# Attention: the next heads' q and k turns, their projections and the second output move in another order

## What was changed

Turn of half 0 of a head's q and k moves from step 0 of the head before it to step 5 of the head before that; half 1 moves from step 1 to step 0, and the two projections from steps 2 and 3 to steps 1 and 2. On TensorE all of them now stand behind the tile's transposes (before, three of the four stood ahead of them). The moves by ScalarE and VectorE follow: the half-1 copy, its subtraction and the two comparisons into `bits` now stand behind pt_hi and pt_lo of their step. Half 0 of head 1 is turned and moved ahead of the loop. The DMA waits count accordingly. On ScalarE the output move of step 3 (the second of a head) stands ahead of the step's exponential; that of step 0 stays behind it. No instruction is added or left out but for the extra waits.

```diff
--- before.py
+++ after.py
@@ -276,8 +276,8 @@
         def chunks_before(h):
 
             if not isinstance(h, int):
-                return h * 5 + 3
-            return 4 if h == 0 else h * 5 + 3 - (4 if h == HEADS else 0)
+                return h * 5 + 4
+            return 5 if h == 0 else h * 5 + 4 - max(h - (HEADS - 2), 0) - (3 if h == HEADS else 0)
 
         def live(i, s, lag, count, per=1):
 
@@ -299,6 +299,10 @@
         def has_next(i, j):
 
             return not isinstance(i, int) or i * 2 + j + 1 < HEADS
+
+        def has_second(i, j):
+
+            return not isinstance(i, int) or i * 2 + j + 2 < HEADS
 
         def has_last(i, j):
 
@@ -352,11 +356,11 @@
 
             def place_next(j, h):
 
-                sp.wait_ge(prep_moved, chunks_before(h) + 2)
+                sp.wait_ge(prep_moved, chunks_before(h) + 1)
                 place_keys(1 - j)
                 sp.wait_ge(v_split, h + 1)
                 load_v(h + 1)
-                sp.wait_ge(prep_moved, chunks_before(h) + 4)
+                sp.wait_ge(prep_moved, chunks_before(h) + 3)
                 place_bits(1 - j, h + 1)
 
             def loads(i, w, c):
@@ -622,12 +626,6 @@
                             mm(to, qk_lo[j][:, u * P:(u + 1) * P], key_hi[j][:, cols], start=True, stop=False)
                             last = mm(to, qk_hi[j][:, u * P:(u + 1) * P], key_lo[j][:, cols], start=False, stop=True)
                         last.then_inc(scored, 1)
-                    if u == 1 and has_next(i, j):
-                        pe.wait_ge(prep_moved, chunks_before(h) + u)
-                        turn_qk(u, ps_p)
-                    if u in (2, 3) and has_next(i, j):
-                        pe.wait_ge(prep_moved, chunks_before(h) + u)
-                        project(1 - j, u - 2, ps_p)
                     if live(i, s, 2, UNITS):
                         for half in range(2):
                             if not (isinstance(i, int) and n < 3):
@@ -637,9 +635,15 @@
                                 last = nc.tensor.transpose(ps_t[:, half, t * P:(t + 1) * P], probs[:, (s - 2) % 4, kt * P:(kt + 1) * P], ident[:])
                             last.then_inc(turned, 1)
                     if u == 0 and has_next(i, j):
-                        pe.wait_ge(raw_qk_in, (h + 2) * 32)
                         pe.wait_ge(prep_moved, chunks_before(h))
-                        turn_qk(u, ps_p)
+                        turn_qk(1, ps_p)
+                    if u in (1, 2) and has_next(i, j):
+                        pe.wait_ge(prep_moved, chunks_before(h) + u)
+                        project(1 - j, u - 1, ps_p)
+                    if u == QT - 1 and has_second(i, j):
+                        pe.wait_ge(raw_qk_in, (h + 3) * 32)
+                        pe.wait_ge(prep_moved, chunks_before(h) + (4 if has_last(i, j) else 3))
+                        turn_qk(0, ps_p)
                     if live(i, s, 5, 2 * HEADS, 3) and (s - 5) % 3 < 2:
                         g, part = (s - 5) // 3, (s - 5) % 3
                         G = i * 4 + g
@@ -655,7 +659,7 @@
                         if part == 1:
                             last.then_inc(weighted, 1)
                     if u == FINISH_AT and has_last(i, j):
-                        pe.wait_ge(prep_moved, chunks_before(h) + (4 if has_next(i, j) else 0))
+                        pe.wait_ge(prep_moved, chunks_before(h) + (3 if has_next(i, j) else 0))
                         finish_head(h - 1)
 
             pe.wait_ge(made, 3)
@@ -666,6 +670,8 @@
             for half in range(2):
                 pe.wait_ge(prep_moved, 2)
                 project(0, half, ps_t[:, half])
+            pe.wait_ge(raw_qk_in, 64)
+            turn_qk(0, ps_p)
             pe.wait_ge(made, 5)
             pe.wait_ge(gates_in, 32)
             pairs(pe, body)
@@ -854,6 +860,14 @@
                 act.wait_ge(qk_turned, h * 2 + half + 1)
                 a(qk_hi[j][:, half * HW:(half + 1) * HW], bank[:, 0:HW], ACT.Copy).then_inc(qk_hi_moved, 1)
 
+            def move_out(i, s):
+                g = (s - 6) // 3
+                G = i * 4 + g
+                act.wait_ge(weighted, G + 1)
+                if g % 2 == 0 and not (isinstance(i, int) and i == 0 and g == 0):
+                    act.wait_ge(finished, i * 2 + g // 2)
+                a(o_sb[:, g % 2 * HW:(g % 2 + 1) * HW], ps_o[:, 0:HW], ACT.Copy).then_inc(o_moved, 1)
+
             def body(i):
                 first = isinstance(i, int) and i == 0
                 for s in slots_of(i):
@@ -863,8 +877,6 @@
                     if isinstance(i, int) and i == PAIRS - 1 and s == 0:
                         act.wait_ge(prep_moved, chunks_before(H + 1))
                         act.dma_start(x_token_rows[:, 0:QT], x_rows[:, 0:QT, 0:DM]).then_inc(x_stored, 16)
-                    if u == 1 and has_next(i, j):
-                        move_qk(1 - j, h + 1, u, ps_p)
                     if live(i, s, 2, UNITS):
                         gb, uu = (s - 2) // 3 % 2, (s - 2) % 3
                         if uu == 0 and not (first and s < 8):
@@ -874,7 +886,11 @@
                             a(pt_hi[gb][:, half * HALF:(half + 1) * HALF, uu * P:(uu + 1) * P],
                               ps_t[:, half, 0:HW].rearrange("p (t c) -> p t c", c=P), ACT.Copy).then_inc(hi_moved, 1)
                     if u == 0 and has_next(i, j):
-                        move_qk(1 - j, h + 1, u, ps_p)
+                        move_qk(1 - j, h + 1, 1, ps_p)
+                    if u == QT - 1 and has_second(i, j):
+                        move_qk(j, h + 2, 0, ps_p)
+                    if live(i, s, 6, 2 * HEADS, 3) and u == 3:
+                        move_out(i, s)
                     if live(i, s, 0, UNITS):
                         c = slice(s % 4, s % 4 + 1)
                         act.wait_ge(bias_ready, n + 1)
@@ -882,13 +898,8 @@
                             act.wait_ge(turned, n * 2 - 6)
                         a(probs[:, s % 4].rearrange("p (h c) -> p h c", h=2), ps_s[:, 2 * (s % 2):2 * (s % 2) + 2, 0:HW], ACT.Exp,
                           bias=stats[:, 2, c], scale=stats[:, 1, c], accum_out=sums[:, j, u:u + 1]).then_inc(exp_done, 1)
-                    if live(i, s, 6, 2 * HEADS, 3) and (s - 6) % 3 == 0:
-                        g = (s - 6) // 3
-                        G = i * 4 + g
-                        act.wait_ge(weighted, G + 1)
-                        if g % 2 == 0 and not (first and g == 0):
-                            act.wait_ge(finished, i * 2 + g // 2)
-                        a(o_sb[:, g % 2 * HW:(g % 2 + 1) * HW], ps_o[:, 0:HW], ACT.Copy).then_inc(o_moved, 1)
+                    if live(i, s, 6, 2 * HEADS, 3) and u == 0:
+                        move_out(i, s)
 
             move_qk(0, 0, 0, ps_p)
             move_qk(0, 0, 1, ps_o)
@@ -901,6 +912,7 @@
             act.wait_ge(first_copied, 2)
             act.wait_ge(prep_moved, 4)
             a(qk_hi[0][D:P, :], bits[0:D, :].bitcast(F32), ACT.Copy).then_inc(first_copied, 1)
+            move_qk(1, 1, 0, ps_p)
             pairs(act, body)
 
 
@@ -1064,10 +1076,6 @@
                         c = slice(s % 4, s % 4 + 1)
                         dve.wait_ge(scored, n + 1)
                         v_.tensor_reduce(stats[:, 0, c], ps_s[:, 2 * (s % 2):2 * (s % 2) + 2, 0:HW], AX.XY, ALU.max).then_inc(max_found, 1)
-                    if u == 1 and has_next(i, j):
-                        move_qk(1 - j, h + 1, u, ps_p)
-                    if u in (2, 3) and has_next(i, j):
-                        move_bits(1 - j, h + 1, u - 2, ps_p)
                     if u == 3 and has_last(i, j):
                         dve.wait_ge(guarded, h)
                         v_.reciprocal(inv[:], sums[:, 1 - j]).then_inc(inverted, 1)
@@ -1079,7 +1087,11 @@
                             v_.tensor_tensor(pt_lo[gb][where], ps_t[:, half, 0:HW].rearrange("p (t c) -> p t c", c=P),
                                              pt_hi[gb][where].bitcast(F32), ALU.subtract).then_inc(lo_moved, 1)
                     if u == 0 and has_next(i, j):
-                        move_qk(1 - j, h + 1, u, ps_p)
+                        move_qk(1 - j, h + 1, 1, ps_p)
+                    if u in (1, 2) and has_next(i, j):
+                        move_bits(1 - j, h + 1, u - 1, ps_p)
+                    if u == QT - 1 and has_second(i, j):
+                        move_qk(j, h + 2, 0, ps_p)
                     if u == FINISH_AT and has_last(i, j):
                         if isinstance(i, int) and i == PAIRS:
                             v_.memset(chosen[:, TT], 0.0)
```

## The program it belongs to

```python
def _attn_ref(q, k, v, proj):                      # q, k, v: (2, 8, 768, 64), proj: (64, 6)
    q_bits = (np.einsum('bhsd,dk->bhsk', q, proj) > 0).astype(np.int64)
    k_bits = (np.einsum('bhsd,dk->bhsk', k, proj) > 0).astype(np.int64)
    ...
    mask = q_bucket[:, :, :, None] == k_bucket[:, :, None, :]
    scores = np.where(mask, scale * np.matmul(q, k.transpose(0, 1, 3, 2)), -1000000000.0)
    scores = scores - np.max(scores, axis=-1, keepdims=True)
    attn = np.exp(scores)
    attn = attn / (np.sum(attn, axis=-1, keepdims=True) + 1e-09)
    return np.matmul(attn, v).astype(np.float32)

def reference(**kwargs):
    attn_out = _attn_ref(...)
    x = attn_out.transpose(0, 2, 1, 3).reshape(1536, 512)
    x = _moe_ref(x=x, ...)                         # one of 8 experts for each token
    return _moe2_ref(x=x, ...)                     # 512 -> 2048 -> 512
```

## Baseline

| | before |
|---|---|
| median of 3 runs (lowest to highest) | 810.99 us (810.89 to 811.6) |
| the profiled execution's own time / its span | 810.57 us / 808.9 us |
| TensorE busy, of the span | 771.7 us (95%) |
| VectorE / ScalarE / GpSimd busy, of the span | 52% / 42% / 45% |
| attention, stretch 145 to 170 us: granted TensorE clock | 1.00 |
| row maximum (L1066), mean of one | 953 ns |
| pt_lo subtraction (L1079), mean of one, two in a tile step | 546 ns |
| comparison into bits (L1038), stretch 200 to 260 us, mean of one | 668 ns |
| exponential (L883) / output move (L891), same stretch, mean of one | 995 ns / 488 ns |
| from one turn of the second q and k half to the next (146.16 to 162.61 us) | 16.45 us, one head |

### Profiler output for the unedited kernel

One profiled execution on the slowest core, in us unless ns is written; L12 is line 12 of the kernel. 1 busy time (PEld: TensorE's weight loads), 2 busy tenths in 40 slices (PEclk: granted clock), 3 DMA queues, 4 the chain that ended last, 5 costly groups with the idle time before them and its releaser, 6 DMA issues.

```text
span 808.9 us, 13956 instructions
## 1 busy us (share of the span) xinstructions
PE 771.7 (95%) x4117; PEld 662.0 (82%) x4118; DVE 418.9 (52%) x768; ACT 343.1 (42%) x688; POOL 360.4 (45%) x459
## 2 busy tenths in 40 slices
PE   5899999999999749999999999999999999999996
PEld 4799999989999637888888888888888888888885
DVE  5888888888888674212212222244433443343332
ACT  4877877787778534212122222222222322222221
POOL 3334443444335253999999999339000100010001
PEclk9999999999999959999999999999999999999999
DMA  6476484445544368666676766512000100010001
GB/s 157 120 207 173 118 213 119 111 121 132 145 118 147 133 188 246 208 204 196 195 206 192 251 193 186 183 53 92 13 14 14 52 1 1 1 52 1 1 0 53
DMA packets 73303, 97.24 MB, mean 120 GB/s; under 512 B 33264, under 2 KB 36080, under 8 KB 73264
## 3 DMA queue, kind: packets, MB, share of 16 engines
q1 hardware_dynamic: 62560, 76.37, 33.9%
q10 hardware_dynamic: 8544, 13.27, 5.0%
q0 software_dynamic: 2160, 7.09, 2.4%
HBM read 59.57 MB, written 19.44 MB: 98 GB/s over the span
## 4 chain that ended last, share of the span: by engine, by line
PE 81%; DMA 5%; DVE 4%; issue 3%; SPq 2%; ACT 2%; POOL 1%; DVEq 0%; POOLq 0%; ACTq 0%
PE ps_s L700 14%; PE ps_s L702 14%; PE ps_s L701 14%; PE ps_t L794 5%; PE ps_t L795 5%; PE ps_t L793 5%; PE ps_t L637 4%; DMA key_lo_mask<-query_lo_hi 3%; PE ps_s L622 3%; PE ps_s L623 2%; PE ps_o L653 2%; PE ps_o L654 2%; PE ps_p L602 2%; PE ps_t L729 2%; DMA query_lo_hi<-query_hi_mask 2%
## 5 line engine op out<-in xcount | busy, mean ns | idle before, releaser
L577 POOL DMA_INDIRECT out_dram<-out_sb,token_of x12 | 11.6, 969 | 229.0 <-ACT out_sb L955 226.3
L883 ACT ACTIVATE probs<-ps_s,stats 128x768 f32<-128x768 f32 x96 | 95.4, 994 | 42.1 <-POOL stats L471 41.5
L1066 DVE TENSOR_REDUCE stats<-ps_s 128x1 f32<-128x768 f32 x96 | 91.5, 953 | 17.8 <-PE ps_s L623 17.4
L1079 DVE TENSOR_TENSOR pt_lo<-ps_t,pt_hi 128x384 fp32r<-128x384 f32 x192 | 96.9, 546 | 6.3 <-ACT pt_hi L874 6.1
L874 ACT ACTIVATE pt_hi<-ps_t 128x384 fp32r<-128x384 f32 x192 | 83.6, 489 | 13.3 <-PE ps_t L637 12.7
L469 POOL TENSOR_SCALAR stats<-stats 128x1 f32<-128x1 f32 x96 | 21.1, 220 | 138.5 <-DVE stats L1066 138.4
L637 PE MATMUL ps_t<-ident,probs 128*128 128x128 f32 x576 | 79.8, 274 | 1.3 <-DVE pt_lo L1079 1.2
L964 ACT ACTIVATE elu_e<-elu_e 128x512 f32<-128x512 f32 x48 | 30.4, 633 | 112.9 <-DVE elu_e L1290 107.9
L522 POOL TENSOR_TENSOR w_lo<-stage,w_hi 128x1024 fp32r<-128x1024 f32 x32 | 77.5, 2422 | 0.0
L522 POOL TENSOR_TENSOR w_lo<-late_stage,w_hi 128x1024 fp32r<-128x1024 f32 x32 | 77.0, 2423 | 0.0
L700 PE MATMUL ps_s<-w_hi,gT_hi 128*128 128x512 f32 x192 | 75.6, 394 | 0.0
(11 more groups left out here) (183 smaller groups left out, 1680.8 us busy)
## 6 DMA issues: line engine op xcount, KB each, us to landing
stage<-in_moe_w_dram SPq DMA_DIRECT2D x72, 256.0 KB, 3.2
late_stage<-in_moe_w_dram SPq DMA_DIRECT2D x56, 256.0 KB, 3.3
key_hi_hi<-query_hi_mask SPq DMA_DIRECT2D x30, 192.0 KB, 3.8
x_slots<-x_rows SPq DMA_DIRECT2D x19, 257.0 KB, 4.8
y_dense<-y_sb ACTq DMA_DIRECT2D x19, 256.5 KB, 3.8
xg<-x_slots ACTq DMA_DIRECT2D x16, 257.0 KB, 4.0
raw_qk<-in_q_dram SPq DMA_DIRECT2D x16, 192.0 KB, 3.2
raw_v<-in_v_dram SPq DMA_DIRECT2D x16, 192.0 KB, 2.8
```

Of the source, the lines that this page charges most:

```text
L883: a(probs[:, s % 4].rearrange("p (h c) -> p h c", h=2), ps_s[:, 2 * (s % 2):2 * (s % 2) + 2, 0:HW], ACT.Exp, bias=stats[:, 2, c], scale=st ...
L1066: v_.tensor_reduce(stats[:, 0, c], ps_s[:, 2 * (s % 2):2 * (s % 2) + 2, 0:HW], AX.XY, ALU.max).then_inc(max_found, 1)
L1079: v_.tensor_tensor(pt_lo[gb][where], ps_t[:, half, 0:HW].rearrange("p (t c) -> p t c", c=P), pt_hi[gb][where].bitcast(F32), ALU.subtract). ...
```

## Expected

The prediction took TensorE to bound the attention. Three waits going or shrinking save 7 us, one new wait costs 3 to 4, so about 4 us saved: 807.0 us, range 804.3 to 809.8.

## Timing with the edit

The edit saved 0.71% of the run time.

| | before | after |
|---|---|---|
| median of 6 runs each (lowest to highest) | 811.37 us (810.89 to 815.07) | 806.68 us (805.12 to 807.76) |
| ratio, 95% interval | | 0.9929 (0.9912 to 0.9947) |
| span of the profiled execution | 808.9 us | 805.6 us |
| last finish_head starts (end of the attention) | 279.08 us | 273.47 us |
| start of a head's finish_head to the next head's, mean of 13 | 16.38 us | 16.12 us |

The kernel is faster by 0.7%; the medians are 4.7 us apart. In the traces, one execution of each kernel, the attention ends 5.61 us earlier, but the span of the profiled execution is only 3.3 us shorter.

What follows compares the result with a forecast made beforehand.

Steps and rivals of the forecast that it cites:

- TensorE bounds the attention: Attention, 145 to 170 us: TensorE busy 24.39 of 25 us, so only idle time, about 0.6 us, can be saved.
- finish_head's wait: End of each head: finish_head starts 0.23 us late; output move ahead of the exponential saves about 0.2 us in 14 heads, 2.8 us.
- The turn's wait: Turn of the second half waits for VectorE to empty ps_p, 2.2 us in all; a full step between should remove it.
- the placing wait: Next head's first scores wait 2.1 us for the placing of bits; that chain starts about 2.4 us earlier.
- One new wait: Second projection, each head: TensorE ready after about 2.4 us, VectorE after 2.7; costs 0.2 to 0.3 us, 3 to 4 in 15 heads.
- The sum of 4 us in the attention: Attention: 7 us from three waits that go or shrink, against 3 to 4 us for one new wait; about 4 us saved.
- Experts and dense layers start and end that much earlier: Behind the attention: these layers are TensorE's too, so they should start and end about 4 us earlier.

## Review

### Why the forecast was nearly right in time, and which of its steps failed

The main cause of the 0.7%: ScalarE moves the second half of a head's output ahead of a 1 us exponential, so that TensorE's finish_head (the last product of a head) no longer waits for it. This alone took the kernel from 811.06 to 807.18 us (ratio 0.9949) and the end of the attention from 279.08 to 275.16 us. The turns and projections one step ahead add about 2.4 us on top, 804.72 against 807.16 us in kernels that share one other edit in the experts. Without the output move they cost: 817.4 us, ratio 1.0071.

The forecast was 4 us saved, and the medians are 4.7 us apart (811.37 and 806.68 us). The time was close, but in part by luck: two terms of the sum were too small, an interaction was missed, and the times can't settle whether part of the gain was lost again behind the attention.

**TensorE bounds the attention, so only its idle time can be saved: held.** Its idle time between 145 and 170 us fell from 0.61 to 0.13 us, and the attention ended 5.61 us earlier.

**finish_head's wait goes, worth 0.2 us in each of 14 heads, 2.8 us: the mechanism held, and the size was too small.** The output move alone ended the attention 3.9 us earlier. The start of finish_head behind the transposes fell from 0.89 to 0.66 us in 12 heads and from 1.05 to 0.65 us in the 15th, 3.2 us in all; 0.45 us more was there before the first finish_head, about as much as two traces of the same attention differ (275.16 and 275.70 us). The last head's wait of 0.7 us stayed. The waits of TensorE's matmuls named only two heads. The gap showed in the starts on the timeline and in the weight loads, which stood idle ahead of finish_head 5.1 us in 14 heads, and 1.0 us in one after.

The Trainium skill says, in Perfetto Trace Analysis, Identifying the Most-Contended Engine, that matmul busy time is a poor measure of the room left on TensorE because pipelined matmuls look smaller, and names the weight loads' busy share as one of two to use instead. In this case's trace the two do differ: between 145 and 170 us the matmuls were 98% busy before the change (24.39 of 25 us) and the weight loads 92% (22.90 us). Here the matmuls are the ones that look fuller.

**The turn's wait (2.2 us) and the placing wait (2.1 us) go: the waits went, but new waits took their place.** The turn waited for VectorE to empty the one bank, and the next head's scores for the DMAs that place its bits. With the output move in both kernels, the turns made the attention 2.27 us shorter in one pair of traces and 1.7 us in another. In the first pair 1.53 us of it came before the first finish_head, where the second head's first scores had waited 1.67 us for the placing of bits. That leaves 0.7 us for all later heads. From the kernel before to the changed one, the weight loads' waits for the first half's move (6.0 us) and the placing DMA (2.9 us) gave way to waits for the comparison into bits (3.8 us), for x_rows (2.8 us) and to 3.9 us more for pt_lo. The last two were not in the forecast.

**One new wait, 0.2 to 0.3 us a head, 3 to 4 us in all: right.** The weight load of the second projection waits for VectorE's comparison 3.8 us in 14 heads, 0.27 us each.

**The sum of 4 us in the attention: too small.** It was 5.6 us. The output move had 2.8 us in the sum and brought 3.9. The turns and projections had 4.3 us less 3 to 4, about 1 us, and brought 1.7 to 2.3. The waits of 2.2 and 2.1 us were read from the matmuls, where the weight loads showed 6.0 and 2.9 us; that fits the second miss, but no run isolates it. A head shortened from 16.38 to 16.12 us over 13 heads, which is 3.4 us. Another 1.7 us was won by the time of the first finish_head (39.99 to 38.26 us), and the rest in the last two heads.

**Not seen: the two parts of the change depend on each other.** The forecast added the output move as a term of its own. But the projection that leaves step 3 had covered half a microsecond of the exponential there. With it gone and the move still behind the exponential, finish_head starts 1.40 us behind the transposes instead of 0.66, in 12 of 16 heads: 12.0 us of idle weight loads, and the attention ends at 284.97 us.

**Experts and dense layers start and end that much earlier: the start held, the end is not settled.** The first expert matmul started 5.65 us earlier, but the span of the profiled execution was only 3.3 us shorter. TensorE stood for 2.25 us ahead of expert tile 2, as VectorE's move of its rows lay behind an output that needs the gate values, and their load took 3.6 us to land against 1.9 us before. In this pair of traces the gap there (2.65 us from the matmul before tile 2 to its first, against 0.53 us) is 2.1 of the 2.35 us lost between the first expert matmul and the end; the last 0.2 us were not traced.

That the change causes this loss is not shown. With the turns and projections behind the transposes but no step earlier, the attention ended at 278.48 us, within 0.6 us of the kernel before; the load still took 3.1 us, and TensorE stood for 1.63 us ahead of tile 2. From the start of the last finish_head to the end of the span, that trace has 531.0 us, and the one whose attention ended at 284.97 us has 531.6, against 529.8 us before and 532.1 us after the change. So the trace of the kernel before, with its load of 1.9 us, is the short one whichever way the attention moved. And the 95% interval of the ratio, 0.9912 to 0.9947, is 4.3 to 7.1 us, which holds the attention's 5.6 us whole. With VectorE's order changed in the experts, the wait for the gate values was gone, but TensorE waited 1.0 and 2.2 us (290 to 480 us) for weights that GpSimd had still to convert; the kernels with that order took 805.36 and 804.72 us, ratios 0.9924 and 0.9920, which can't be told from the 0.9929 of the change alone.

What stays open: with the turns and projections moved behind the transposes but no step earlier, the kernel took 813.7 us, 6.5 us more than with the output move alone. The trace, taken from its fastest execution, shows 3.3 us of that in the attention, 2.3 us of them by the second finish_head, where the placing of bits waited longer (2.02 against 1.45 us once). Also open is why the load of the gate values took 1.9 us in one trace and 2.9 to 3.6 us in the others.

### What to carry to other kernels

On a bound TensorE, look for small steady gaps between the starts of its instructions and in the waits of its weight loads; 0.2 us a head in 12 heads was all but invisible in the waits of its matmuls, and here it was worth most of the gain. Before work is moved off a step, ask what it covered there: the same move of turns and projections cost 0.7% or won 0.3%, depending on one copy on another engine. And before a loss in a later stage is put down to a change, look at that stage in traces of other kernels: here the kernel before had the only short load of eight traces, and that looked like a cost of the change.

### What the runs showed of the hardware that was not expected

The same 3 KB load, issued about 35 us behind the start of the last finish_head in every kernel, took 1.9 us to land in one trace and 2.9 to 3.6 us in seven others. Each is one execution of one kernel, and what sets the time is not known. A difference of up to 1.7 us behind such a load, read from one trace each, may be the load's alone.
